# First units in PSUM banks of their own, loads by need, and an alternating order of the products in block 0

**Profiler page.** One profiled execution on the slowest core, in us unless ns is written; L12 is line 12 of the kernel. 1 busy time (PEld: TensorE's weight loads), 2 busy tenths in 40 slices (PEclk: granted clock), 3 DMA queues, 4 the chain that ended last, 5 costly groups with the idle time before them and its releaser, 6 DMA issues.

```text
span 484.0 us, 10972 instructions
## 1 busy us (share of the span) xinstructions
PE 469.3 (97%) x4332; PEld 420.2 (87%) x4332; DVE 260.2 (54%) x525; ACT 233.1 (48%) x481; POOL 174.5 (36%) x236
## 2 busy tenths in 40 slices
PE   7788999999999999999999999999999999999996
PEld 7678898889988989889898889988899999998885
DVE  4865888365654464565555346566753334435440
ACT  3787475546553354633545256555554444443001
POOL 4897713323213332133220122325556666630000
PEclk9989999999999999999999999999999999999999
DMA  8993085033332223430111113211014111000101
GB/s 259 304 385 130 1 288 144 19 101 116 117 111 79 63 81 111 155 112 27 53 58 59 57 68 100 59 58 54 13 45 151 46 43 45 1 0 12 55 0 67
DMA packets 26035, 44.11 MB, mean 91 GB/s; under 512 B 2944, under 2 KB 12416, under 8 KB 25984
## 3 DMA queue, kind: packets, MB, share of 16 engines
q1 hardware_dynamic: 25984, 43.40, 28.4%
HBM read 38.67 MB, written 4.72 MB: 90 GB/s over the span
## 4 chain that ended last, share of the span: by engine, by line
PE 85%; issue 4%; POOL 3%; DMA 2%; DVE 2%; ACT 2%; SPq 1%; DVEq 0%; POOLq 0%; ACTq 0%
PE banks L912 37%; PE banks L897 24%; PE banks L1045 12%; PE banks L847 2%; PE banks L828 2%; PE banks L767 2%; PE banks L800 2%; DMA v_in<-in_v 1%; PE banks L866 1%; PE banks L782 1%; PE banks L810 1%; DMA w_out_raw<-in_w_out 1%; POOL prob L625 1%; SPq L454 1%; POOL q_halves L596 1%
## 5 line engine op out<-in xcount | busy, mean ns | idle before, releaser
L912 PE MATMUL banks<-w_out_high,g_high 128*128 128x512 f32 x288 | 114.9, 399 | 0.5 <-ACT stage L1485 0.5
L912 PE MATMUL banks<-w_out_low,g_high 128*128 128x512 f32 x288 | 113.3, 393 | 0.0
L912 PE MATMUL banks<-w_out_high,g_low 128*128 128x512 f32 x288 | 112.2, 389 | 0.0
L625 POOL TENSOR_TENSOR prob<-prob,small 128x432 f32<-128x432 f32 x24 | 22.6, 942 | 187.9 <-DVE small L1161 187.9
L897 PE MATMUL banks<-x_high,w_in_high 128*128 128x384 f32 x256 | 89.0, 347 | 1.4 <-DVE g_low L1254 1.2
L897 PE MATMUL banks<-x_high,w_in_low 128*128 128x384 f32 x256 | 86.6, 338 | 0.0
L897 PE MATMUL banks<-x_low,w_in_high 128*128 128x384 f32 x256 | 86.3, 337 | 0.0
L1252 DVE CAST g_high<-banks 128x384 fp32r<-128x384 f32 x72 | 39.8, 553 | 64.1 <-ACT banks L1477 60.4
L912 PEld LDWEIGHTS banks<-w_out_high,g_low 128*128 128x128 f32 x288 | 54.1, 188 | 12.2
L912 PEld LDWEIGHTS banks<-w_out_high,g_high 128*128 128x128 f32 x288 | 54.0, 188 | 10.7 <-ACT stage L1485 0.9
L912 PEld LDWEIGHTS banks<-w_out_low,g_high 128*128 128x128 f32 x288 | 54.2, 188 | 8.4
(11 more groups left out here) (115 smaller groups left out, 759.4 us busy)
## 6 DMA issues: line engine op xcount, KB each, us to landing
v_win<-in_v_win SPq DMA_DIRECT2D x24, 256.0 KB, 3.0
v_in<-in_v SPq DMA_DIRECT2D x32, 168.0 KB, 3.8
k_t<-in_k SPq DMA_DIRECT2D x16, 290.0 KB, 4.0
q_t<-in_q SPq DMA_DIRECT2D x24, 192.0 KB, 3.6
k_win<-in_k_win SPq DMA_DIRECT2D x20, 216.0 KB, 3.8
w_out_raw<-in_w_out SPq DMA_DIRECT2D x16, 256.0 KB, 4.9
w_in_raw<-in_w_in SPq DMA_DIRECT2D x16, 256.0 KB, 9.8
sides_raw<-in_w_in SPq DMA_DIRECT2D x16, 256.0 KB, 2.9
```

The source lines that it names most:

```text
L625: nc.gpsimd.tensor_tensor(x, x, s["inv"][:, 0:W].rearrange("p (t o) -> p t o", o=1).broadcast_to([P, W, KW]), ALU.mult).then_inc(band_norm ...
L912: last = nc.tensor.matmul(acc[:, t], x[:, g % GB, rows], w[:, tile], start=(f == 0 and i == 0), stop=(f == FT - 1 and i == 2))
```

**Old kernel.**

| | before |
|---|---|
| median of 3 runs | 484.28 us (484.28 to 486.68) |
| profiled execution, its own time | 486.18 us |
| span of the profile | 484.0 us |
| TensorE matmuls busy | 469.3 us, 97% of the span |
| VectorE busy | 260.2 us, 54% |
| ScalarE busy | 233.1 us, 48% |
| GpSimd busy | 174.5 us, 36% |
| DMA | 44.11 MB, mean 91 GB/s |

**Reference program.**

```python
def attention(q, k, v):                  # q, k, v: (4, 8, 576, 64), float32
    # pooled: q, k, v averaged over groups of 4 positions, softmax over 144, output repeated 4 times
    # local: softmax over the keys with |i - j| < 4
    return out_up + out_local

def moe(x, w_in, w_out):                 # x: (2304, 512), w_in: (512, 2048), w_out: (2048, 512)
    h = x @ w_in
    g = h * np.tanh(np.log1p(np.exp(h))) # mish
    return g @ w_out

x = attention(q, k, v).transpose(0, 2, 1, 3).reshape(2304, 512)
out = moe(x, w_in, w_out)
```

**Change tried.** Units 0 to 3 get two PSUM banks each, for scores, transposes and outputs alike; before, the scores of units 0 to 3 alternated between two pairs of banks and their transposes and outputs shared two other pairs. The waits that guarded the shared banks go, and others come in their place. The loads are issued in another order: the inputs of units 0 to 3 with three tiles of `w_in` among them first, then unit 4's and weight tiles in turn. The first two first products are begun with two of their four K tiles, and the rest of block 0 alternates one first product and one second product. The remainders of `w_out` move from VectorE to GpSimd, the pooled normalization of units 0 to 3 from GpSimd to ScalarE, and ScalarE changes its function table 9 times instead of 13 in the head and block 0, after its first table. Before the first unit stand 15 dummy matmuls instead of 18, and 18 more, instead of 20, stand between the operations of the first units. The orders of all engines in block 0 are new. Nothing changes after block 0.

```diff
 MISH_TABLES = "mish"
-WARM_UP = 18
-BUSY = 2


 def before(n):
@@ -289,27 +287,27 @@
             i = stage_of(m)
             return stage[:, i] if i < 2 else spare_stage[:, i - 2] if i < 2 + TT else last_stage[:]

+        def own_banks(n):
+            return banks[:, 2 * n:2 * n + 2]
+
         def band_of(n):

-            return banks[:, 2 * (n % 2):2 * (n % 2) + 2][:, :, 0:BAND] if n < AHEAD else ATT_BAND
+            return own_banks(n)[:, :, 0:BAND] if n < AHEAD else ATT_BAND

         def pooled_scores_of(n):
             if n < AHEAD:
-                return banks[:, 2 * (n % 2):2 * (n % 2) + 2][:, :, BAND:BAND + G]
+                return own_banks(n)[:, :, BAND:BAND + G]
             return ATT_POOLED

         def turn_bank(n):
-            return acc[:, 1:3] if n < AHEAD else att[:, 0:2]
-
-        def out_bank(n):
-            return banks[:, 4:6] if n < AHEAD - 1 else acc[:, 1:3]
+            return own_banks(n) if n < AHEAD else att[:, 0:2]

         def x_out(n):
-            return out_bank(n)[:, :, 0:HALF] if n < AHEAD else ATT_OUT
+            return own_banks(n)[:, :, 0:HALF] if n < AHEAD else ATT_OUT

         def out_pool(n):

-            return out_bank(n)[:, :, HALF:HALF + GU] if n < AHEAD else ATT_OUT_POOL
+            return own_banks(n)[:, :, HALF:HALF + GU] if n < AHEAD else ATT_OUT_POOL

         def band_scores_of(n):
             return band_of(n).rearrange("p h (t k) -> p h t k", k=KW)
@@ -481,50 +479,64 @@
                         sp.dma_start(out[TB * j + P * t:TB * j + P * (t + 1), :], staged(m)).then_inc(stored[stage_of(m)], 16)

                 load_q(0)
-                load_v(0)
                 load_const()
                 load_k(0)
+                load_q(1)
+                load_k(1)
+                load_q(2)
+                load_v(0)
+                load_k(2)
+                load_q(3)
+                load_v_win(0)
+                load_k(3)
+                load_v(1)
+                load_v_win(1)
+                load_w_in(0)
+                load_v(2)
+                load_v_win(2)
+                load_v(3)
+                load_w_in(1)
+                load_v_win(3)
+                load_w_in(2)
+                load_q(4)
+                load_k(4)
+                load_k_win(4)
                 load_w_out(0)
-                load_q(2)
-                load_q(1)
-                load_v_win(0)
-                load_k(1)
-                load_w_in(0)
-                load_q(4)
-                load_v(1)
-                load_k(2)
-                load_w_in(2)
-                load_k(3)
-                load_w_in(1)
-                load_q(3)
+                load_w_in(3)
                 load_w_out(1)
-                load_v(3)
-                load_k_win(4)
-                load_v(2)
+                load_masks()
+                load_w_in(4)
+                load_w_out(2)
                 load_v(4)
-                load_v_win(1)
-                load_k(4)
-                load_v_win(2)
-                load_w_in(4)
...
@@ -629,6 +641,8 @@
                 def normalize_pooled(n):
                     s = work(n)
                     pool.wait_ge(pooled_inv, n + 1)
+                    if n == AHEAD:
+                        pool.wait_ge(pooled_normal, AHEAD)
                     x = chunks(s)
                     nc.gpsimd.tensor_tensor(
                         x, x, s["inv"][0:GR, W:].rearrange("p (t c o) -> p t c o", c=1, o=1).broadcast_to(
@@ -640,55 +654,72 @@
                     nc.gpsimd.tensor_tensor(w_in_low[:, f], w_in_raw[:, f], w_in_high[:, f].bitcast(F32),
                                             ALU.subtract).then_inc(w_in_split, 1)

+                def low_out(f):
+                    pool.wait_ge(w_out_rounded, f + 1)
+                    nc.gpsimd.tensor_tensor(w_out_low[:, f], w_out_raw[:, f], w_out_high[:, f].bitcast(F32),
+                                            ALU.subtract).then_inc(w_out_split, 1)
+
                 pool_q(0)
-                pool_v(0)
                 pool_q(1)
                 pool_q(2)
+                pool_v(0)
                 normalize_band(0)
+                pool_q(3)
+                normalize_band(1)
                 pool_v(1)
-                normalize_pooled(0)
-                normalize_band(1)
+                normalize_band(2)
+                pool_v(2)
+                normalize_band(3)
+                pool_v(3)
                 low_in(0)
-                normalize_pooled(1)
-                pool_q(3)
-                normalize_band(2)
-                normalize_pooled(2)
-                pool_v(2)
-                pool_v(3)
-                normalize_pooled(3)
-                normalize_band(3)
+                low_in(1)
                 pool_q(4)
+                low_in(2)
+                low_out(0)
+                low_in(3)
+                low_out(1)
+                low_in(4)
+                low_out(2)
+                normalize_band(4)
+                normalize_pooled(4)
+                low_in(5)
+                low_out(3)
                 pool_v(4)
-                low_in(1)
-                low_in(2)
-                low_in(3)
-                low_in(4)
-                low_in(5)
+                pool_q(5)
                 low_in(6)
...
@@ -732,9 +763,8 @@
             @block.tensor
             def _(pe):
                 def scores_free(n):
-                    if 2 <= n <= AHEAD:
-                        pe.wait_ge(shifted, n - 1 + n // AHEAD)
-                        pe.wait_ge(exp_pool, n - 1 + n // AHEAD)
+                    if n == AHEAD:
+                        pe.wait_ge(x_split, 2)
                     elif n > AHEAD:
                         out_taken(pe, n - 1)
                         pe.wait_ge(prob_copied, 2 * n)
@@ -784,12 +814,9 @@
                     last.then_inc(pooled_scored, 1)

                 def turns_free(n):
-                    if n == 0:
-                        pe.wait_ge(const_loaded, 16)
-                    elif n < AHEAD:
-                        pe.wait_ge(prob_copied, 2 * n)
-                    else:
-                        pe.wait_ge(exp_pool, n + 1)
+                    pe.wait_ge(const_loaded, 16)
+                    pe.wait_ge(exp_pool, n + 1)
+                    if n >= AHEAD:
                         out_taken(pe, n)

                 def turn_band(n):
@@ -815,8 +842,6 @@

                     s = work(n)
                     pe.wait_ge(prob_copied, 2 * n + 2)
-                    if 1 <= n < AHEAD - 1:
-                        pe.wait_ge(x_split, n)
                     pe.wait_ge(v_pooled, pair(n) + 1)
                     for tiles in one_batch(n):
                         half, place_of = pooled_of(n, tiles.start)
@@ -860,29 +885,17 @@
                     band_scores(n)
                     window_outputs(n - 1)

+                SPARE = own_banks(AHEAD - 1)[:, 1, 0:P]
+
                 def keep_busy(count, place=hidden[:, 1, 0:P]):
                     pe.wait_ge(zeroed, 3)
                     for _ in range(count):
                         nc.tensor.matmul(place, zeros, zeros, start=True, stop=True)

-                def busy_for_turns(n):
-                    pe.wait_ge(prob_copied, 2 * n)
-                    keep_busy(BUSY, turn_bank(n)[:, 0, 0:P])
-
-                def busy_for_outputs(n):
-                    if n == AHEAD - 1:
-                        pe.wait_ge(prob_copied, 2 * n + 2)
-                    elif n:
-                        pe.wait_ge(x_split, n)
-                    keep_busy(BUSY, out_bank(n)[:, 0, 0:P])
-
                 def first_product(j, f, tiles=range(KT)):
                     g = FT * j + f
-                    if g == 0 and tiles[0] == 0:
-                        pe.wait_ge(x_split, AHEAD - 1)
-                    if g == 0:
-                        pe.wait_ge(shifted, AHEAD)
-                        pe.wait_ge(exp_pool, AHEAD)
+                    if g < HB and tiles[0] == 0:
+                        pe.wait_ge(x_split, 2 + g)
                     if g >= HB:
                         pe.wait_ge(g_split, g - HB + 1)
                     if j == 0:
@@ -916,83 +929,80 @@
                     if f < FT - 1 and tiles[-1] == TT - 1:
                         last.then_inc(g_used, 1)

-                keep_busy(WARM_UP)
+                keep_busy(15)
                 band_scores(0)
                 pooled_scores(0)
-                keep_busy(BUSY)
-                keep_busy(BUSY)
+                keep_busy(2)
                 band_scores(1)
+                keep_busy(2)
                 pooled_scores(1)
-                keep_busy(BUSY)
-                keep_busy(BUSY)
+                keep_busy(2)
+                band_scores(2)
+                keep_busy(3, SPARE)
                 turn_band(0)
-                band_scores(2)
                 pooled_scores(2)
-                keep_busy(BUSY)
                 turn_pooled(0)
-                keep_busy(BUSY)
+                keep_busy(3, SPARE)
```

(204 more changed lines are left out.)

140 lines of the change are left out of this document (35 added, 105 removed).

**Effect.** The edit saved 0.61% of the run time.

The changed kernel takes 483.13 us (median of 20 executions, 480.56 to 484.01), the kernel before 485.29 us (20 executions beside it); the ratio is 0.9939, 95% interval 0.992 to 0.9958. That is 0.6% faster, 3.0 us by the ratio (0.0061 x 485.29; the two medians lie 2.2 us apart), where 5 us were forecast. A second measurement gave 482.02 us and 0.9936 (0.9916 to 0.9955). The forecast stood on 484.28 us before; 5 us less than 485.29 us would be 480.3 us.

What follows compares the result with a forecast made beforehand. TensorE, full once block 0's products run, was taken to set the time; only the head and block 0's stalls could move. Terms -7 + 1 + 1 = -5 us gave 479.0 us, range 474.5 to 483.5.

Steps and rivals of the forecast that it cites:

- The starting point: Head, before block 0's products: first two K tiles of the first product at about 26 us, 7 us earlier.
- I take back 1 us for halves that wait for units 2 and 3: Start of block 0's first products: small pieces of a unit keep their lengths, so halves wait, costing 1 us.
- the stall ahead of the third product: Block 0, ahead of the third first product: the 1.22 us stall stays or turns into a similar one.
- the low clock: Start of the products: the low clock, 0.68 of full in one stretch, stays, only earlier.
- 1 us of new stalls: Over block 0: one second product, about 2 us, hides mish and split; 1 us charged with ScalarE work in between.
- room for the `w_out` remainders: GpSimd: 32 instead of 16 weight remainders, 1.25 us each; busier but has room.
- The other side: Block 0's four units: ScalarE or GpSimd holds back mish or normalization, about 2.5 us each, to 489 us; slower 0.10.

**Why the prediction was right in direction and too large.**

**The starting point was right.** Forecast was that the first first product begins at about 26 us instead of 32.96, since the inputs of the first four units no longer wait behind weights. It began at 26.21 us. In a kernel with the new orders but the old list of loads it began at 31.13 us; with the new banks alone in the old kernel it began at 36.54 us. So the loads and the orders made for them carry this gain; the banks alone do not (whether the new orders would do without them was not run).

**The step that failed: "I take back 1 us for halves that wait for units 2 and 3".** This term should have held everything that comes between the first and the third first product beyond what the kernel before has there. Taking 7 us and giving back 1, the third would have started near 33.6 us; it started at 37.63. Between the two starts lie 6.7 us in the kernel before and 11.4 us in the changed one: 4.7 us more, not 1. By the rows of the two timelines they are 3.2 us in which TensorE stood still in the middle of a group of 32 small matmuls, because its next block of instructions had not come; 1.6 us for the products at half clock (0.50, the level of 1.2 GHz) for longer; 1.3 us for unit 4's scores, which the kernel before had made ahead of its start, so that a part of the earlier start was no gain; less 1.4 us around the stall ahead of the third product, which is gone. Of the low clock the forecast said that it stays, only earlier; it stayed twice as long, 6.8 us against 3.4 us. Of the stall it said that it stays or turns into a similar one; that it went is luck, and without it the gain would have been about 1 us smaller. That 483.13 us lies just inside the stated range of 474.5 to 483.5 us says nothing for the sum, which gave 479.

**The main cause, shown.** The gain ends in a lack of instructions. TensorE's instructions come in blocks of 256 (35 transfers of 16 KB for 8925 recorded instructions; breaks after the 705th and the 961st), and in the kernel before and the changed one alike it breaks off after the 961st. The change made TensorE pass the 256 ahead of that point in 4.3 us, while the instructions behind them took 7.6 us to come through DMA queues full of loads. With unit 4's band scores moved behind the first two first products, so that long matmuls fill that block, the break and the low clock were gone and the kernel took 478.23 us, 4.9 us less than the changed kernel (3.8 us less than in its second measurement) and 1.5% less than the one before. With the order kept and the weight loads held back instead, the break fell to 0.1 us and the kernel took 479.43 us. Without this break the two kernels are thus 1.5% and 1.2% faster than the one before, 7.2 and 5.8 us, where 5 us were forecast. The sign was there to be read: the kernel before has a break of 1.30 us at the same count, just ahead of its first product, and the forecast gave it no term.

**The clock is the second half of the loss.** Of the 20 executions of the changed kernel three had a mean granted clock of 1.00 and spans of 478.8 to 479.1 us, four had 0.995 or 0.996 and 479.6 to 480.5 us, and thirteen had 0.991 or 0.992 and a median span of 481.6 us: about 2.6 us for the long low stretch. The kernel with the scores moved had 476.0 to 477.1 us: another 2.6 us or so for the break itself. This is an estimate, as it takes the break to be equally long in all executions, and only one of them was profiled. A standstill of 4.3 us made by a late load of data, with no lack of instructions, brought the low clock as well, so it follows from the standstill and not from what caused it. The Trainium skill, "TensorE: Matmul & The Clock Gate", Part 1, puts it as "the default state is throttled, and activity releases the throttle"; these traces agree, with 0.50 behind each of the seven standstills of 2.4 us or more that were profiled (2.49, 2.65, 2.97, 3.17, 4.28, 4.65 and 6.74 us).

**Block 0 was charged too much.** The forecast counted 1 us of new stalls for the alternation of first and second products. From 40 us on TensorE waits 0.6 us inside block 0, the kernel before 1.4 us, and the 1.22 us ahead of the third first product is gone. What the alternation alone is worth is open: putting TensorE's old order back while the other engines kept the new one took 500.97 us, with 14.9 us of waits for the split of `g`, and shows only that the four orders belong together. GpSimd had room for the `w_out` remainders, as forecast (189.1 us busy, 39%).

**The other side did not come.** A hold-up at each of the four units of block 0, to 489 us, would have needed ScalarE or GpSimd to be late with a mish or a normalization each time; the longest such wait in block 0 is 0.6 us.

**What to carry to other kernels.**

Count instructions, not only time: where a stretch of many tiny matmuls stands while loads fill the DMA, TensorE can use up its instructions faster than they come, and a break labelled "issue" in the middle of a group, at the same count of TensorE's records in two kernels, is the sign. Put long matmuls there, or hold back loads that nothing needs yet; one moved line was worth more here (3.8 to 4.9 us) than the rest of the change (2.2 to 3.0 us). When a start is brought forward, price what stands between the new start and steady work on its own, and count a standstill of a few microseconds with the half clock that follows.

**What the hardware showed that I had not expected.**

- In the traces where TensorE had to wait for the block of 256 instructions behind record 961, it ran 6.7 us (kernel before), 7.6 and 7.3 us (the changed kernel twice) after the boundary before was passed, while loads saturated the DMA, and 4.9 us with the loads held back; with the new banks alone the transfer ended only 7.6 us after that boundary. The transfer itself took 1.1 to 1.4 us, and about 1.5 us passed from its end to the first instruction.
- One kernel can have two kinds of executions on the same chip: with the dummies written as fewer, wider matmuls, three took 476.9 to 478.1 us with the clock near 1.00, and three 482.2 to 483.1 us with 0.992 or 0.993. The profiled one, of the second kind, had its break of 2.49 us after record 705; that the first kind had none is likely, not shown.
- The clock can be at half through most of the head for little: without the 18 dummies between the small operations it was at half from 11 to 31.6 us, and the kernel took 481.56 us, 2.1 to 3.3 us more than the two kernels without a break (479.43 and 478.23 us) and no more than the changed kernel (483.13 and 482.02 us).
